# Attention, MLP and routed experts on one core: another order on VectorE, more zero products, and a later second MLP run

**Profiler page.** How to read it: one execution, slowest core, us unless ns; L and a number is a source line. 1 busy time by engine, 2 the same in 40 slices (tenths; PEclk the granted TensorE clock), 3 DMA queues, 4 the chain that set the end, 5 groups by cost and what they waited for, 6 DMA issues and landing times.

```text
span 561.7 us, 10237 instructions
## 1 busy us (share of the span) xinstructions
PE 540.9 (96%) x3349; PEld 441.9 (79%) x3350; DVE 259.8 (46%) x576; ACT 260.0 (46%) x567; POOL 94.8 (17%) x191
## 2 busy tenths in 40 slices
PE   6889999999999999999999999999999999999996
PEld 6778877888888778888877877777778888887785
DVE  4756765445533113532321344559588222227821
ACT  2767985465634333442433333552287222227711
POOL 2638870000000000030000023003111211211101
PEclk9979999999999999999999999999999999999999
DMA  8684232323200000030000036404499411115400
GB/s 252 202 266 126 99 104 75 101 88 110 79 1 1 0 1 0 2 76 1 0 1 0 1 69 211 175 1 98 160 405 341 150 39 39 37 56 203 159 0 25
DMA packets 23834, 52.70 MB, mean 94 GB/s; under 512 B 3567, under 2 KB 3903, under 8 KB 23792
## 3 DMA queue, kind: packets, MB, share of 16 engines
q1 hardware_dynamic: 20720, 45.00, 25.6%
q0 software_dynamic: 3072, 7.15, 3.8%
HBM read 44.80 MB, written 7.14 MB: 92 GB/s over the span
## 4 chain that ended last, share of the span: by engine, by line
PE 74%; DVE 6%; ACT 6%; DMA 5%; issue 5%; POOL 1%; SPq 1%; DVEq 0%; POOLq 0%; ACTq 0%
PE bank L639 70%; DMA xg<-x_rows,gidx 2%; ACT bank L983 2%; PE bank L864 1%; DVE wexp L1210 1%; DMA qd<-in_q 1%; PE bank L831 1%; ACT wexp L976 1%; PE bank L674 1%; DMA vW<-in_v 1%; PE bank L762 1%; POOL token_of_place L565 1%; DMA token_of_place<-tok_id,place 1%; SPq L347 1%; DVE maxr L1223 1%
## 5 line engine op out<-in xcount | busy, mean ns | idle before, releaser
L639 PE MATMUL bank<-x_hl,win_hi 128*128 128x512 f32 x384 | 119.2, 391 | 0.0
L1274 DVE SCALAR_TENSOR_TENSOR hexp<-hexp,bank 128x512 f32<-128x512 f32 x48 | 33.0, 687 | 142.2 <-ACT hexp L1032 142.2
L1030 ACT ACTIVATE hexp<-bank 128x512 f32<-128x512 f32 x48 | 28.8, 600 | 127.4 <-PE bank L639 127.4
L639 PEld LDWEIGHTS bank<-x_hl,win_hi 128*128 128x128 f32 x384 | 72.0, 188 | 16.5
L639 PE MATMUL bank<-wout_hi,g_hi 128*128 128x512 f32 x192 | 77.5, 404 | 0.7 <-issue 0.7
L639 PE MATMUL bank<-wout_lo,g_hi 128*128 128x512 f32 x192 | 75.9, 395 | 0.0
L639 PE MATMUL bank<-wexp,xs_hi 128*128 (+1 forms) x240 | 74.7, 392 | 1.0 <-DVE wexp L1210 1.0
L639 PE MATMUL bank<-wout_hi,g_lo 128*128 128x512 f32 x192 | 75.4, 395 | 0.0
L639 PE MATMUL bank<-x_hl,win_lo 128*128 128x512 f32 x192 | 75.3, 392 | 0.0
L565 POOL DMA_INDIRECT token_of_place<-tok_id,place x12 | 13.0, 1082 | 282.9 <-issue 162.1
L639 PE MATMUL bank<-wexp,hs_hi 128*128 (+1 forms) x240 | 59.8, 400 | 0.4 <-DVE wexp L1210 0.4
(11 more groups left out here) (187 smaller groups left out, 737.1 us busy)
## 6 DMA issues: line engine op xcount, KB each, us to landing
estage<-in_w SPq DMA_DIRECT2D x40, 512.0 KB, 5.6
vW<-in_v SPq DMA_DIRECT2D x24, 192.0 KB, 4.2
stage<-in_w_in SPq DMA_DIRECT2D x16, 256.0 KB, 2.8
stage<-in_w_out SPq DMA_DIRECT2D x16, 256.0 KB, 2.6
kT<-in_k SPq DMA_DIRECT2D x8, 400.0 KB, 5.8
qd<-in_q SPq DMA_DIRECT2D x8, 384.0 KB, 5.8
x_rows<-xrow SPq DMA_DIRECT2D x2, 1026.0 KB
x_rows<-xrow_last SPq DMA_DIRECT2D x1, 1026.0 KB
```

The source lines that it names most:

```text
L639: return pe.matmul(o, l, r, start=start, stop=stop, skip_group_check=True)
L1030: act.activation(hexp[:, F % 2, :], HB[F % 2][:, :], ACT.Relu, scale=-1.0).then_inc(h_neg, 1)
L1274: dve.scalar_tensor_tensor(out=hexp[:, F % 2, :], in0=hexp[:, F % 2, :], scalar=-1.0, in1=HB[F % 2][:, :], op0=ALU.add, op1=ALU.max).then_ ...
```

**Timings so far.**

| what | before |
|---|---|
| median of 3 runs | 562.11 us (561.24 to 562.15) |
| profiled execution, its own time | 563.47 us |
| its span | 561.7 us |
| TensorE matmuls busy | 540.9 us (96%) |
| VectorE busy | 259.8 us (46%) |
| ScalarE busy | 260.0 us (46%) |
| GpSimd busy | 94.8 us (17%) |
| first 80 us of the span | attention |
| from 89.84 us on | MLP, then experts |

**Reference program.**

```python
k_sum = k.reshape(B, H, nb, block, D).max(axis=3)
v_sum = v.reshape(B, H, nb, block, D).mean(axis=3)
scores_l = scale * np.matmul(q, k.transpose(0, 1, 3, 2))
scores_s = scale * np.einsum('bhsd,bhnd->bhsn', q, k_sum) + np.log(block)
scores_all = np.concatenate([np.where(mask_l, scores_l, -1e9), scores_s], axis=-1)
a = np.exp(scores_all - np.max(scores_all, axis=-1, keepdims=True))
a = a / (np.sum(a, axis=-1, keepdims=True) + 1e-09)
attn = np.matmul(a, np.concatenate([v, v_sum], axis=2))
...
h = x @ w_in                                            # (1536, 512) @ (512, 2048)
g = np.where(h > 0.0, h, np.exp(np.minimum(h, 0.0)) - 1.0)
x = g @ w_out
...
out[mask] = gate_w[mask, None] * eom[mask, e, None] * (np.maximum(x[mask] @ w1[e], 0.0) @ w2[e])
```

**Patch.** Three edits. `WARM` is the number of zero products at the start of TensorE. `FIRST_UP` says behind which step of the attention loop the runs `up(0)` and `up(1)` stand: with the step UNITS + 2 = 26, `up(1)` follows `turn_p(23)` and `values(22)`, where it stood before both. In VectorE's loop the maxima of unit i come ahead of the epsilon sum of unit i - 1, and the copy of the value products stands between the maxima and their scaling.

```diff
-        WARM = 20
+        WARM = 32
...
-        FIRST_UP = {UNITS - 1: 0, UNITS + 1: 1}
+        FIRST_UP = {UNITS - 1: 0, UNITS + 2: 1}
...
             for i in range(UNITS + AV_BEHIND):
+                if i < UNITS:
+                    maxima(i)
+                if 0 <= i - AV_BEHIND - 1 < UNITS:
+                    keep_x(i - AV_BEHIND - 1)
+                if i < UNITS:
+                    scale_max(i)
                 if 0 <= i - 1 < UNITS:
                     add_eps(i - 1)
-                if i < UNITS:
-                    maxima(i)
-                if 0 <= i - 1 < UNITS:
                     invert(i - 1)
-                if i < UNITS:
-                    scale_max(i)
-                if 0 <= i - AV_BEHIND - 1 < UNITS:
-                    keep_x(i - AV_BEHIND - 1)
                 if i == FIRST_CHAIN + 1:
                     activate(0)
                 if 0 <= i - 1 < UNITS:
                     norm(i - 1)
```

**Forecast.** TensorE, ScalarE and VectorE were taken to limit the first 90 us in turns, with the MLP keeping TensorE full behind; 1.5 + 2 + 0.9 = 4.4 us gained gives 557.7 us, range 555.0 to 561.0 us.

**After the run.** The edit saved 0.51% of the run time.

The kernel with the change takes 558.92 us (median of 6 runs, 556.16 to 560.23) against 561.85 us for the kernel before (6 runs, 560.17 to 562.15). The ratio is 0.9949 with a 95% interval of 0.9930 to 0.9969, so it is faster by 0.5%, 2.9 us. The profiled execution took 558.31 us, its span is 556.6 us. That is 5.1 us less than the span of the profile before, but that profile came from an execution of 563.47 us, 1.6 us above the median of its kernel and above all six of its runs: the two traces side by side show more than the change is worth.

A forecast was written before the change was run, and what follows sets the result against it.

The forecast's parts named there:

- the start: First 16 us of TensorE: 12 more zero products fill the idle gap, keep the clock high, bring the means about 1.5 us sooner.
- The middle: Attention loop: maxima ahead of the sums remove most of ScalarE's 5.7 us of waits (11 times); 2 us taken as gain.
- The cap: From 60 to 70 us ScalarE is busy 9.88 of 10, TensorE 9.84: nothing left there; elsewhere TensorE soon limits.
- The end: Last values and first second-layer product: moving the second MLP run hides the copy, removing waits of 0.27 and 0.69 us: 0.9 us.

**Why the prediction was right, and where it was not.**

The prediction was 557.7 us with a range of 555.0 to 561.0 us; the kernel took 558.92 us. The direction and the range hold, with some luck in the number: of the forecast 4.4 us, the 1.5 us of the start were not there, and the order brought 0.7 us more than its 2. The main cause is shown: VectorE's new order makes the kernel faster. With the new order alone and nothing else changed it ran at 0.9952 of the time of before (0.9933 to 0.9972), which is the whole gain of the change (0.9949).

**The middle, 2 us from the order: right in mechanism, and in size within the interval.** The reason given was that ScalarE waits for scaled maxima that stand behind the sums of the unit before, and that TensorE and ScalarE, full elsewhere, cap the gain at 2 of 5.7 us. Measured: 0.0048 of 560.56 us, 2.7 us (1.6 to 3.8). The cycle is shown from both sides. With the maxima ahead of the sums but the copy of the value products left in its place the ratio was 0.9966 (0.9942 to 0.9990), and VectorE's waits for the exponentials fell from 9.0 to 1.1 us between 48 and 82 us, ScalarE's for the maxima from 2.4 to 0.6. With the copy alone moved to the front, ahead of sums and maxima, it was 1.0035 (1.0018 to 1.0051), and ScalarE's waits rose from 2.4 to 4.5 us. In the old order the maxima of unit i could not start before the exponentials of unit i - 1 had ended, though their scores lay ready (those of unit 14 from 53.4 us on, their maxima began at 55.26 us); then ScalarE had to wait for the maxima.

What the step had too large is that most of ScalarE's 11 waits vanish. From 20 to 120 us they were 5.7 us before, and 3.2 us in 6 waits with the order alone; 2.6 us with the maxima alone ahead, 9.5 us with the copy alone ahead. They go the same way as the time in all three, but they are no exact measure: in the profile of the whole change they are still 5.0 us, and with only the zero products changed, which left the time as it was, 7.4 us. VectorE's wait for the exponentials shows more clearly where the old order held things up: 14.2 us in 17 waits before, 0.2 us after. As a measure of the gain it is no better: with the copy alone ahead it fell to 12.5 us, and the kernel was slower. Only what reaches TensorE counts. From 48 to 82 us TensorE was not busy for 2.0 us with the old order (and the second MLP run moved), and for 0.5 us with the order alone; another 1.4 us of lead between the same two traces was there when the means of phase 1 began, at 24.44 and 22.85 us. The cap stood as the step said: from 60 to 70 us ScalarE is busy 9.88 us before and 9.89 after.

**The start, 1.5 us from 12 more zero products: this step failed.** With 32 zero products and nothing else changed the ratio was 0.9998 (0.9985 to 1.0011). Two things were wrong. First, the loss that was to be won back, a clock of 0.61 from 12 to 16 us behind a gap of 2.65 us, stands in that one profile only. In four other profiles with 20 zero products of this size the gap was 0.71, 1.06, 1.57 and 2.00 us and the clock from 12 to 16 us 1.00 each time. The 20 products took 5.95 us in the profile of before and 6.94 to 7.39 us in those four, so in the profile of before the very same products ended sooner and left the longer gap. The Trainium skill says in "TensorE: Matmul & The Clock Gate", in the part on the HAM clock gate, that the point at which the clock switches differs from run to run. The different ends of the same products would fit that, but the granted clock reads 1.00 from 1.7 to 8 us in all five profiles, so the switch itself is not seen here. Second, the start is followed by transfers: in the trace after, the means of phase 0 start 1.67 us sooner but the last of V for the next means is there only 0.5 us sooner.

**The end, 0.9 us from the second run of the MLP: neither shown nor excluded.** The idle times of 0.27 and 0.69 us vanish in every trace that has this edit. Alone it measured 0.9991 (0.9971 to 1.0012), 0.5 us with more uncertainty than that.

**What the sum left out** is that TensorE stalls where it waits for no other engine and no data. It does so at two fixed places of its stream. With 20 zero products the first is inside the transposes of unit 3 (2.48, 2.25, 2.34, 2.70, 1.77 and 0.97 us in six traces). With 32 it is 24 weight loads earlier, in the means of phase 1, where one trace shows 0.24 us and in the other TensorE was waiting for V just before. In the means of phase 2 it comes after 72 records with 20 products (0.86, 0.32, 0.47, 1.35 and 3.79 us, in one trace only as 0.26 us between weight loads), and after 48 records with 32 (1.24 and 2.86 us). The shift is 24 records, and 12 more zero products are 64 - 40 = 24 records. So the added products moved the stall, they did not remove it, and in the trace after, the 5.1 us by which the means of phase 2 were ahead at 41 us shrank to 2.2 us by unit 17, with a stall of 1.24 us, a wait for V of 0.91 us and the lower clock in between. The whole change with 20 products of 192 columns in place of 32 of 120 has the stall at its old place, and still 0.9944 (0.9928 to 0.9961), so the place of the stalls is worth nothing that can be measured here.

The sum by what was measured is 0 + 2.7 + 0.5 = 3.2 us against 2.9 us for the whole.

**What to carry to other kernels.**

On an engine that executes in order, put the work whose inputs are ready, and on which the next engine depends, ahead of work that still has to wait; and look for the wait at the engine that stands still in the wrong place (14.2 us of VectorE here) as well as at the one that starves behind it. Neither wait is the gain: that is what the fullest engine gets of it (here 2.7 us). A granted clock that is low in one profile is a fact about one execution until a second profile shows it: here its 1.5 us were a third of the sum and were not there. Warm-up products cost instructions too, and these move whatever sits at a fixed place of the stream.

**What the runs showed of the hardware.**

- The stalls of TensorE at fixed places of its instruction stream, 0.2 to 3.8 us long. At the first place the transfers are nearly saturated: from 28 to 31 us before, the DMA engines were 99.3% busy with data, and one packet of the instruction queue q8 moved among it.

```profile
q1 hardware_dynamic: 452, 1.12, 99.3%
q8 instruction: 1, 0.02, 2.5%
```

At the second place they need not be: during the 0.86 us before, from 47.4 us on, the DMA engines were 3% busy.

- What the stalls have in common is such a packet. In the eight traces TensorE stood still at these places 13 times for 0.3 us or more with nothing named but "issue", and each time it went on 2.3 to 2.9 us after a packet of q8 had begun: before, packets at 28.2 and 45.7 us, work again at 30.63 and 48.25 us; with only the zero products changed, a packet at 42.9 us and work at 45.59 us. That the stall is a late fetch of TensorE's instructions is inferred from this, from its place in the stream and from the label; no run changed the fetch alone, and the trace does not say whose instructions q8 carries. The Trainium skill, in "Runtime: NRT & Kernel Launch" under "Instruction fetch mechanics", says that each engine's instructions are refilled in blocks of 16 KiB through the sequencer's own DMA queue and that crossing a block is mostly hidden. Both agree, if the stall is the fetch: over the span of before, 25 packets of q8 moved 0.41 MB, 16.4 KB each, and in that trace TensorE stalled behind two of them; those two stalls were 2.48 and 0.86 us.
- Behind a gap of 2.48 us the granted clock stood at 0.50, the level of 1.2 GHz, from 30 to 34 us and TensorE ran at about half speed. With the maxima alone ahead of the sums it stood at 0.50 there too, behind a gap of 1.77 us. Behind gaps of 1.24 and 0.91 us with 0.65 us of work between them it fell as well, to 0.51 from 46 to 48 us; behind a single gap of 0.97 us (28 to 31 us, the copy alone ahead) it stayed at 1.00.
